# Opening stages without products of the zero state, query loads ahead of weight loads, expert products one at a time between levels, and an earlier start of the inverse's low half

**Profile.** How to read it: one execution, slowest core, us unless ns; L and a number is a source line. 1 busy time by engine, 2 the same in 40 slices (tenths; PEclk the granted TensorE clock), 3 DMA queues, 4 the chain that set the end, 5 groups by cost and what they waited for, 6 DMA issues and landing times.

```text
span 1323.7 us, 27999 instructions
## 1 busy us (share of the span) xinstructions
PE 1276.0 (96%) x11217; PEld 1038.7 (78%) x11217; DVE 640.5 (48%) x1512; ACT 407.6 (31%) x949; POOL 463.0 (35%) x525
## 2 busy tenths in 40 slices
PE   6888999999999999999999999999899999999998
PEld 3657999999999999999999999999545555555554
DVE  6765556666666666766666666533411111111111
ACT  4443333344434333343334343422111111111110
POOL 7545332334334333333334333323332222222221
PEclk9999999999999999999999999999999999999999
DMA  7332010020101121110101010015273133311000
GB/s 229 97 89 63 27 39 28 28 39 22 39 20 39 28 34 28 32 28 28 39 28 34 27 33 14 20 51 154 63 189 127 45 107 128 130 37 35 29 29 1
DMA packets 49118, 74.79 MB, mean 56 GB/s; under 512 B 8569, under 2 KB 37665, under 8 KB 48992
## 3 DMA queue, kind: packets, MB, share of 16 engines
q1 hardware_dynamic: 41504, 61.91, 16.6%
q0 software_dynamic: 7488, 11.08, 2.8%
HBM read 61.59 MB, written 12.75 MB: 56 GB/s over the span
## 4 chain that ended last, share of the span: by engine, by line
PE 85%; DVE 5%; issue 3%; DMA 3%; POOL 2%; ACT 1%; another core or an unknown queue 0%; SPq 0%; POOLq 0%; DVEq 0%
PE ps L1259 23%; PE ps L1495 11%; PE ps L1271 11%; PE ps L1485 11%; PE ps L1131 3%; PE ps L1220 3%; PE ps L1228 3%; PE ps L1156 2%; PE ps L1148 2%; PE ps L1159 2%; PE ps L1226 2%; PE ps L1504 2%; PE ps L1115 2%; PE ps L1203 1%; DMA gates_dram<-gate,slot 1%
## 5 line engine op out<-in xcount | busy, mean ns | idle before, releaser
L1259 PE MATMUL ps<-xh,wgh 128*128 128x256 f32 x864 | 263.6, 305 | 0.5 <-issue 0.5
L1259 PE MATMUL ps<-xl,wgh 128*128 128x256 f32 x864 | 243.4, 282 | 0.0
L1259 PE MATMUL ps<-xh,wgl 128*128 128x256 f32 x864 | 242.8, 281 | 0.0
L411 POOL TENSOR_TENSOR gl<-sg,gh 128x256 fp32r<-128x256 f32 x144 | 105.9, 735 | 362.8 <-ACT gh L967 348.3
L1495 PE MATMUL ps<-W,hT 128*128 x496 | 166.9, 490 | 4.2 <-DVE hT L909 3.3
L1259 PEld LDWEIGHTS ps<-xh,wgh 128*128 128x128 f32 x864 | 163.8, 190 | 7.9 <-issue 7.0
L1485 PE MATMUL ps<-W,xsT 128*128 x372 | 167.8, 600 | 2.1 <-ACT xsT L1094 1.2
L1259 PEld LDWEIGHTS ps<-xl,wgh 128*128 128x128 f32 x864 | 164.3, 190 | 0.5 <-issue 0.5
L1259 PEld LDWEIGHTS ps<-xh,wgl 128*128 128x128 f32 x864 | 163.7, 189 | 0.0
L1495 PEld LDWEIGHTS ps<-W,hT 128*128 128x128 f32 x496 | 94.9, 192 | 77.5 <-issue 20.7
L642 DVE TENSOR_TENSOR MP<-ps,mE 128x512 f16<-128x512 f32 x126 | 87.2, 692 | 126.7 <-PE ps L1148 126.0
(11 more groups left out here) (203 smaller groups left out, 2365.5 us busy)
## 6 DMA issues: line engine op xcount, KB each, us to landing
W<-w_dram SPq DMA_DIRECT2D x16, 1536.0 KB, 12.0
betaT<-betaT_dram SPq DMA_DIRECT2D x48, 128.0 KB, 3.0
kin<-kv_dram SPq DMA_DIRECT2D x24, 192.0 KB, 3.3
kqT<-qT_dram SPq DMA_DIRECT2D x48, 96.0 KB, 2.6
vin<-kv_dram SPq DMA_DIRECT2D x24, 192.0 KB, 2.4
x_dram<-x2r SPq DMA_DIRECT2D x24, 192.0 KB, 2.0
stage<-w_gate_dram SPq DMA_DIRECT2D x6, 384.0 KB, 4.9
woT<-woT_dram SPq DMA_DIRECT2D x1, 2304.0 KB, 11.8
```

Of the source, the lines that this page charges most:

```text
L411: pool.tensor_tensor(gl[n % 2][:, :], gp[n % 2][:, :], gh[n % 2][:, :].bitcast(F32), ALU.subtract).then_inc(gl_ok, 1)
L1259: mm = pe.matmul(ps[n % 2][:, kind * TB:(kind + 1) * TB], w[:, kind, a, cs], v[m % 2][:, a, :], start=(a == 0 and x == 0), stop=(a == KT - ...
```

**Old kernel.**

| | us |
|---|---|
| median of three runs | 1323.89 |
| the profiled execution | 1325.37 |
| its span | 1323.7 |
| opening stages 0, 1, 2 (between first gram products) | 30.16, 35.60, 34.83 |
| a body stage | 35.50 |

**Task.**

```
k_n = k / (norm(k) + 1e-6)
state = 0
for t in range(S):                       # S = 768, 4 batches, 8 heads, D = 48
    y[t] = q[t] @ state
    state += b[t] * outer(k_n[t], v[t] - k_n[t] @ state)
x = y as rows (3072 x 384)
x = (sigmoid(x @ w_gate) * (x @ w_val)) @ w_out          # 384 -> 1536 -> 384
expert = argmax of (x / |x|) @ (expert_emb / |expert_emb|).T / tau
out = softmax weight of that expert * relu(x @ w1[expert]) @ w2[expert]
```

**Modification.**

- The keys_state and the St product of outputs_y are left out for the chunks 0 to 3, whose state is zero; W is computed from the values `vin` directly. This concerns the openings 1 and 2 and the bodies 3 and 4.
- Four stage buffers instead of two (NST; the second pair of xh and xl now shares their memory). SyncE issues masks and expert vectors first, then woT, blocks 0 to 3, values; in a stage keys, beta, queries, values, six blocks. The clearing of the regions comes after stage 1's blocks.
- The wait for all 18 blocks moves from TensorE's body 3 to its first projection and to ScalarE's body 3; TensorE waits for 12 at the body's start.
- The expert products are issued one at a time in stage 0, where fillers stood, with their copies on ScalarE; expert_weights comes in stage 0 too.
- GpSimd clears its tiles before anything else; in a stage it does the first weight block, keys, the second block, the inverse's low half, four blocks, and then the squares of the chunk after next. The presets MP 1 to 3 move to ScalarE. VectorE runs norm_a before the gram masks and norm_b, norm_c behind them. ScalarE copies two blocks before W; x_high comes after level 3.
- In a body inverse_low of a half waits for that half's CT (`ct_ok`) only.
- State update after level 1 instead of inside level 2; other counts of fillers; in the tail 36 instead of 30 and 7 more behind the first row transposes. SyncE reports expert 1's weights earlier.

The three places below show the order of instructions, before and then after.

On TensorE, from the first product of opening 1 to level 1: St is the state, kqT and kbT the keys, L1276 and L1302 are fillers, XTs and Xs parts of the inverse, W and BA give the outputs.

The diff, cut to its core:

```diff
@@ -277,38 +284,41 @@
                 sp.dma_start(betaT[64 * r:64 * r + 64, :, :], betaT_d[g, r:r + 1, :].to_broadcast([64, NPAIR * P]).rearrange("k (a t) -> k a t", t=P)).then_inc(bT_in, 16)
 
         def load_weights(n):
-            if n >= 2:
-                sp.wait_ge(wl_ok, n - 1)
+            if n >= NST:
+                sp.wait_ge(wl_ok, n - NST + 1)
             if n < NCG:
                 m, c = divmod(n, F1 // CH)
                 src = (wg_d, wv_d)[m // KT][(m % KT) * P:(m % KT + 1) * P, c * CH:(c + 1) * CH]
             else:
                 src = wo_d[(n - NCG) * 2 * P:(n - NCG + 1) * 2 * P, :].rearrange("(f p) d -> p f d", p=P)
...
-        sp.dma_start(mE[:, :, :], emask_d).then_inc(const_in, 16)
         sp.wait_ge(const_ok, 5)
         load_q(0)
-        sp.dma_start(emb[:, :], emb_d).then_inc(emb_in, 16)
-        sp.dma_start(tau[:, 0:1], tau_d.to_broadcast([P, 1])).then_inc(emb_in, 16)
-        sp.dma_start(ids[:, :], ids_d).then_inc(emb_in, 16)
-        sp.dma_start(rt[:, :], rt_d).then_inc(emb_in, 16)
-        load_v(0)
+        sp.dma_start(woT[:, :, :], woT_d.rearrange("(a p) f -> p a f", p=P)).then_inc(wot_in, 16)
         load_weights(0)
         load_weights(1)
-        sp.dma_start(woT[:, :, :], woT_d.rearrange("(a p) f -> p a f", p=P)).then_inc(wot_in, 16)
-        sp.wait_ge(pad_ok, 3)
-        for r in range(0, REG // P, PADR):
-            k = min(PADR, REG // P - r)
-            sp.dma_start(reg_d.rearrange("(p r) c -> p r c", p=P)[:, r:r + k, :], pad[:, 0:k, :]).then_inc(init_ok, 16)
-        sp.dma_start(gate_d.rearrange("(p r) c -> p (r c)", p=P), pad0[:, :]).then_inc(init_ok, 16)
+        sp.dma_start(ids[:, :], ids_d).then_inc(rt_in, 16)
+        sp.dma_start(rt[:, :], rt_d).then_inc(rt_in, 16)
...
                 load_beta(s + 1)
-            if 1 <= s < NG:
+            if s < PRE:
+                load_q(s + 1)
+                if s > 0:
+                    load_v(s)
+                for n in range(6 * s + 4, min(6 * s + 10, NCW)):
+                    load_weights(n)
+            elif s < NG:
                 load_v(s)
-            if s < PRE:
-                for n in range(6 * s + 2, 6 * s + 5):
-                    load_weights(n)
             if routed(s) is not None:
                 store_rows(routed(s))
-            if s + 1 < NG:
+            if PRE <= s and s + 1 < NG:
                 load_q(s + 1)
-            if s < PRE:
-                for n in range(6 * s + 5, min(6 * s + 8, NCW)):
-                    load_weights(n)
             if s == NG:
                 sp.wait_ge(xl_ok, NG)
...
         def inverse_low(g, hf):
             hs = slice(4 * hf, 4 * hf + 4)
-            wait(pool, xt1_ok, 2 * g + 2)
+            if g < PRE:
+                wait(pool, xt1_ok, 2 * g + 2)
+            else:
+                wait(pool, ct_ok, 2 * g + hf + 1)
...
         def opening(s):
-            squares(s + 1)
             weight_low(6 * s)
+            keys(s + 1)
             if s == 0:
-                weight_low(1)
+                tables()
+            weight_low(6 * s + 1)
             inverse_low(s, 0)
             inverse_low(s, 1)
-            if s > 0:
-                weight_low(6 * s + 1)
-            keys(s + 1)
-            weight_low(6 * s + 2)
             scaled_keys(s + 1)
-            for n in range(6 * s + 3, 6 * s + 6):
+            for n in range(6 * s + 2, 6 * s + 6):
                 weight_low(n)
+            if s + 1 < PRE:
+                squares(s + 2)
...
@@ -807,44 +816,26 @@
 
         def opening(s):
             cg = s - 1 if s > 0 else None
-            if cg is not None:
-                keys_state(cg)
+            norm_a(s + 1)
             gram_masks(s, 0)
             gram_masks(s, 1)
-            if s == 0:
-                expert_norm_a()
+            norm_b(s + 1)
+            norm_c(s + 1)
             for l in range(1, LEVELS):
                 for hf in range(2):
                     half_mask(s, l, hf)
...
-            if s == 0:
+            else:
+                expert_transposed()
                 weight_high(0)
-                weight_high(1)
...
-                if l > 2 or s > 0:
-                    weight_high(6 * s + l - 1)
-                if l == 2 and cg is not None:
+                if l == 3 and cg is not None:
                     x_high(cg)
                 if l == 5:
                     keys_transposed(s + 1)
+                if cg is None and l in (2, 3):
+                    expert_product(l - 1)
+                elif cg is None:
+                    weight_high(max(1, l - 2))
+                elif l > 2:
+                    weight_high(6 * s + l - 1)
+            if cg is None:
+                weight_high(5)
 
         for s in range(NS):
             if s == PRE:
                 act.wait_ge(woe_ok, 1)
+                act.wait_ge(wl_ok, NCW)
...
+            if g < PRE:
+                wait(pe, kT_ok, 2 * g + 2)
+                wait(pe, q_in[par], 32 * (g // 2 + 1))
+                wait(pe, xf_ok, 2 * g)
+            elif q == 0:
                 wait(pe, kT_ok, 2 * g + 2)
                 wait(pe, q_in[par], 32 * (g // 2 + 1))
                 wait(pe, er_ok, 2 * g)
                 wait(pe, xf_ok, 2 * g - 1)
             else:
                 wait(pe, xf_ok, 2 * g)
-                wait(pe, rp_ok, g)
+                wait(pe, rp_ok, g - B)
...
-            wait(pe, rp_ok, cg + 1)
+            if cg < B:
+                wait(pe, v_in, 16 * (cg + 1))
+            else:
+                wait(pe, rp_ok, cg + 1 - B)
             wait(pe, xf_ok, 2 * cg + 2)
+            if cg < B:
+                wait(pe, xl_ok, cg)
+                wait(pe, kT_ok, 2 * min(cg + 2, NG))
             if cg + 1 >= PRE:
                 wait(pe, ba_ok, 4 * min(cg + 2, NG))
             for h in range(H):
-                mm = pe.matmul(pD[:, h * D:(h + 1) * D], XF[:, h, :], Rp[:, h, :], start=True, stop=True)
+                mm = pe.matmul(pD[:, h * D:(h + 1) * D], XF[:, h, :], (vin if cg < B else Rp)[:, h, :], start=True, stop=True)
...
-            pe.matmul(pD[:, 2 * p * D:2 * (p + 1) * D], kqT[cg % 2][:, p, 1, :], St[:, cg % B, p, :], start=True, stop=True)
+            if cg >= B:
+                pe.matmul(pD[:, 2 * p * D:2 * (p + 1) * D], kqT[cg % 2][:, p, 1, :], St[:, cg % B, p, :], start=True, stop=True)
...
+            if n == 0:
+                pe.wait_ge(wl_ok, NCW)
+                pe.wait_ge(woe_lo, 1)
...
-            if cg is not None:
-                keys_state(cg)
             gram(s, 0)
             gram(s, 1)
             if cg is not None:
-                warm(2, pC)
                 weights_w(cg)
-                warm(3, pC)
+                warm(4, pC)
             else:
-                warm(12, pC)
+                expert_transposes()
+                warm(5, pC)
+                expert_product(0)
             first_inverse(s, 0)
             if cg is not None:
                 outputs_y(cg, 0)
                 outputs_y(cg, 1)
-                warm(2, pC)
+                warm(6, pC)
             else:
-                warm(12, pC)
+                expert_product(1)
+                expert_product(2)
             first_inverse(s, 1)
             if cg is not None:
                 outputs_y(cg, 2)
+                outputs_y(cg, 3)
             else:
-                warm(4, pC)
+                expert_product(3)
             for l in range(1, LEVELS):
                 half_masked(s, l, 0)
-                if l == 1 and cg is not None:
-                    outputs_y(cg, 3)
                 half_masked(s, l, 1)
-                if l == 2 and cg is not None:
-                    state_update(cg)
-                elif l == 5:
+                if l == 5:
+                    if cg is None:
+                        pe.wait_ge(wet_ok, 2)
                     key_transposes(s + 1)
+                elif cg is None and l < 4:
+                    expert_product(2 * l + 2)
                 else:
-                    warm(3, pA)
+                    warm(4, pA)
                 half_products(s, l, 0)
                 warm(1, pC)
                 half_products(s, l, 1)
-                if l == 3 and cg is not None:
+                if cg is None and l < 3:
+                    expert_product(2 * l + 3)
+                elif cg is None and l == 5:
+                    expert_weights()
+                elif l == 1:
+                    state_update(cg)
...
```

More of the change, by code:

```diff
@@ L38 @@
 LAG = 3
+NST = 4
 PER = NF // 2
@@ L352, in _ @@
             body(s)
+            if s == 1:
+                clear_regions()
         store_rows(NM - 1)
@@ L357, in _ @@
         sp.wait_ge(x2_out, 32 * NM)
-        sp.wait_ge(wexp[0], 32)
-        sp.sem_inc(w_ready, 1)
+        for e in range(2):
+            sp.wait_ge(wexp[e], 32)
+            sp.sem_inc(w_ready, 1)
         sp.wait_ge(xs_in[2], 16)
@@ L375, in _ @@
     def _(pool):
+        pool.memset(kqT[0][:, :, :, :], 0.0).then_inc(const_ok, 1)
```

(23 more changed lines are left out.)

163 lines of the change are left out of this document (82 added, 81 removed).

**Effect.** Faster: a run takes 1.5% less time than it did.

The changed kernel takes 1302.55 us (median of 4 runs, 1302.46 to 1303.29) against 1323.34: a ratio of 0.9846, 95% interval 0.9827 to 0.9865. A later measurement of the same kernel on another chip gave 0.9855 (0.9833 to 0.9877). The profiled execution took 1302.48 us (span 1300.8) against 1325.4, so the two traces differ by 22.9, the medians by 20.8: the profiled run of before lay high, as the prediction noted.

The account below looks back on a forecast made before the run. Bodies were taken as bound by TensorE's instructions, opening stages by a chain through four engines. Opening -19.9, zero state -3.2, bodies +9.6, tail 0 sum to -13.5 us, giving 1310 us; range 1297 to 1321.

Parts of the forecast that it names:

- gram(0): TensorE's first gram products, in stage 0: with the key transposes 1.5 to 1.8 us earlier, at about 12.3.
- masks of stages 1 and 2: Start of the gram masks on DVE in opening stages 1 and 2: 45.0 and 71.4, a stage costing 26.4 instead of 35.
- gram(3): Gram products that start body 3, after the opening: at 94.8, 19.9 us earlier than before.
- zero state, bodies 3 and 4: TensorE in bodies 3 and 4 loses one keys_state and eight St products: 3.2 us gained.
- contention in the bodies: GpSimd's earlier inverse_low holds DVE's ops: 1.0 us over 21 bodies plus 0.95 nine times, 8.6; 9.6 us lost.
- tail: After the bodies: more fillers, the chain through DMA and GpSimd untouched, a delay of the first rows absorbed; 0 us.
- bodies free: Rival: bodies cost nothing, as DVE's gaps hold GpSimd's steps or the earlier low half helps as much; 1300 to 1301, 22%.
- the forecast's own range: Range of times given to the forecast case itself: 1304 to 1316 us, 50%.
- The sign that I gave for it: Bodies from 5 on: XTs near 1.1 to 1.6 us for one half; XTs still at 425 ns would mean wrong.
- half the opening: Rival, third in the chances: norm steps and masks meet subtractions more often, or woT lands late; 30 us stages, 1317, 15%.
- The slower rival: GpSimd takes the ports at every ct_ok, 2.3 us in each of 21 bodies, 48 in all; about 1349, 8%.
- no effect: Rival: the opening is bound by a load or wait not seen, stages stay at 34; 1322, 5%.

Follow-up runs that it names:

- without the new gate: Kernel before with only the zero state's keys_state and St products left out, inverse_low still waiting for both XTs halves: ratio 0.9958 (0.9941 to 0.9975).
- gate alone: Kernel before with one edit: in the bodies GpSimd's inverse_low waits for ct_ok of its half, not both XTs halves; ratio 0.9989 (0.9974 to 1.0004).
- after with the old gate: Kernel after, but GpSimd's inverse_low waits in the bodies for both XTs halves again, as before; ratio to before 0.9861 (0.9840 to 0.9883).
- the routing steps moved: After with norm_a behind the masks, plus gate_d, gate_b, gate_c and scatter_gates moved later in the bodies: 1286.16 us, ratio to before 0.9715 (0.9691 to 0.9739).

**Why the prediction was right in sum and wrong in a term.**

The time fell in the range, 7.5 us under the forecast. By steps:

| step | forecast | measured |
|---|---|---|
| gram(0) | 12.3 | 11.53 |
| first expert product waits for woT | woT lands near 17, wait 1.5 | product at 17.37, no wait; second trace 16.48, wait 1.66 |
| masks of stages 1 and 2 | 45.0, 71.4 | 45.13, 72.06 |
| gram(3) | 94.8 (-19.9) | 93.72 (-20.95) |
| zero state, bodies 3 and 4 | -3.2 | -3.10, of it 1.8 without the new gate |
| contention in the bodies | +9.6 | +2.9 from body 5 on in the two traces; gate alone, whole kernel: -1.5 (-3.4 to +0.5) |
| tail | 0 | -1.7 in the two traces, within the spread of tails with equal fillers |

The opening. The replay of after's order with before's durations held to about a microsecond at each mark, and named what stands ahead of the masks: squares, the reduce and an L572 held by a subtraction (1.17 us for 1.2 forecast). Moving norm_a confirmed it for stage 1; in stage 2 it was worth only 0.4 us. In part the close agreement is luck. No stage was of the 26 to 27 us that the prediction gave as its sign; two errors cancelled. The slow clock after the idle 2.36 us was missing, and with it stage 1 took 28.54 us. Stage 2, at the full clock, was 24.44 against the 26.4 forecast: its residual and last steps went faster than my sum (21.7 us from the masks to the next gram products, where I had 23.4). And stage 0 isn't steady to a microsecond: the next gram products came at 40.74 here, where its first ones took 3.79 us instead of 2.00, and at 39.87 in the second trace. The share of the parts can't be read from the sum either: alone, the zero state brings 7.7 us and the buffers 6.8 of the 20.95 at body 3; taken out of the changed kernel, the buffers cost 12.9.

The zero state's term was 3.2 for 3.10 measured, but without the new gate the same two bodies gained 1.8: the rest is the gate's help with gl, which the term did not hold.

The bodies: here the prediction failed. The sentence was that level 1's mask comes 1.03 us late and TensorE loses 0.95 "9 times, 8.6", with 0.05 in each of 21 bodies. Three things were off. First, the size: the mask was 0.7 late, TensorE waited 0.4 and an odd body was 0.5 longer. Second, I summed only what the edit delays. An earlier GpSimd is also done earlier: L562 of the keys' norm (quo), held to a mean of 349 ns in the bodies of before, takes 169 as L578 in after (L558 on gs goes the other way, 355 to 498), the even bodies get 0.1 us shorter, and gl no longer comes late in body 3. Third, I took the one quiet body of the earlier trace rows as the price of all. Before's other odd bodies ran up to 36.63, and with the new gate that irregular loss was no larger: 0 to 2.2 us in six profiles with it, 1.3 to 5.1 in four without. The rival "bodies free" (1300 to 1301) described this part; the time lies between it and the forecast's own range.

The sign that I gave for it was wrong as well: XTs stayed at 424 to 427 ns in all bodies, and this would have spoken for "wrong". The held op was CT's second half, 1.59 us. The mechanism was there, one op earlier than I looked. The Trainium skill, "SBUF — State Buffer", section "SBUF: two separate sides", says that VectorE (with two SBUF inputs) and GpSimd share a pair of ports that the first to start holds for its whole instruction. The runs agree: CT, with two SBUF inputs, ends 0.54 us after NL has ended, and VectorE's BA and MP, which read PSUM, take at most 0.70 us in every body. What such a hold cost TensorE was in sum nothing that could be measured.

The rival "half the opening" (stages of 30) is excluded by the stages; with two buffers the stages were 34.65 and 32.85, so its mechanism exists and four buffers are what keeps it away. The slower rival needed GpSimd to go first at each ct_ok; DVE went first each time.

The tail: I took 0, and it stands. The two traces differ by 1.7 us, but tails with equal fillers spread over up to 5.9.

A slip in the chances: the forecast, the free bodies and half of the third rival add to 79.5%, not 78, and the other half with no effect to 12.5, not 14.

**What to carry to other kernels.**

When a kernel is a full body and a chain ahead of it, price an opening by replaying the new order with old durations, stage by stage, and check each idle stretch for the clock that follows: one small norm ahead of the masks cost 0.4 us in the stage where the clock held and 3.2 us in the one where TensorE's longer wait let it fall. A contended port lengthens an op that can be seen in the trace, but price it only where the engine that sets the time waits, and over several bodies; undo the edit and do it alone before the hold is blamed. A further gain of 8.5 us by the traces and 12.3 by the times lay in small waits of 0.4 to 0.6 us that recur in each body, and were open in the same waits table. And before a difference of 2 us between two traces is given to an edit, look at how far the same stretch varies between traces of kernels that don't differ there.

**What the runs showed of the hardware that was not expected.**

A GpSimd record includes its wait for DVE: BA, released with XTs, shows 1.41 us where it takes 1.16 alone, in every body.

In some profiles one odd body is 1.2 to 2.6 us longer, and engines stand still in it with no wait to explain it. At body 19, in both profiles of after and in the one with two buffers, it is VectorE that starts the level 3 mask late, and TensorE waits 1.72, 1.05 and 1.29 us for it. At body 7 of after with the old gate several engines stop together. Of ScalarE and TensorE there:

```profile
257.64 0.59 ACT L918 CAST XTs<-ps 128x512 f16<-128x512 f32 x1 [3.24 <-remote]
```

```profile
257.60 0.31 PE L1161 MATMUL ps<-Xs,CT 128*128 128x64 f16 x5 [1.72 <-issue]
```

1.9 of the 2.9 us that the bodies lost in the trace of after are such a stop. The three profiles with the routing steps moved show none, but neither do the gate alone, norm_a behind the masks and the old tail fillers. The cause of these stops is open, and so is whether they and the smaller excesses of the old gate are one thing.
